# Moving the masking of a linear-attention first pass from VectorE to ScalarE and GpSimd, and some weight loads to another queue

## What was changed

In the first pass ScalarE copies the scores from PSUM to SBUF, and GpSimd masks them there in place with two affine selects a chunk. Alpha gets semaphores of its own (`la0`, `la1`), so that its transposes and the scans no longer wait for q and k. The raw weights of v and of the gate are issued by SP's queue after the loads of chunk 5, and v's first two chunks by SP's queue and not by ScalarE's. ScalarE turns raw q into its high part one chunk later. GpSimd's issues, masks and splits are interleaved anew. The woven passes keep VectorE's masking.

```diff
@@ -365,7 +365,7 @@
             def load_qka(b, c):
                 for n, src in ((LA, alpha), (LQ, q), (LK, k)):
                     sp.dma_start(ld[:, c % LX, n, :, 0:D], src[b, :, c * P:(c + 1) * P, :].rearrange("h p d -> p h d"))\
-                        .then_inc(s[f"ld{c % LX}"], 16)
+                        .then_inc(s[f"{'la' if n == LA else 'ld'}{c % LX}"], 16)
 
             def swap_q(b):
 
@@ -395,8 +395,13 @@
 
             for c in range(LX):
                 load_qka(0, c)
+            for c in range(2):
+                load_v(sp, 0, c)
             for c in range(NC):
                 ahead(0, c, True, True)
+                if c == NC - LX - 1:
+                    load_raw(sp, raw_v, wv, "raw_v")
+                    load_raw(sp, raw_v, w_gate, "raw_gate")
 
             swap_q(0)
             with sp.Fori(1, B - 1) as b:
@@ -456,16 +461,25 @@
                 src, came, _ = piece(i)
                 pool.dma_start(came, src).then_inc(s[f"{PIECES[i][0]}_in"], 16)
 
-
-            pool.wait_ge(s["ld1"], 3 * 16)
+            def masks(c):
+
+                for hf in range(2):
+                    pool.wait_ge(s["sc_there"], 2 * c + hf + 1)
+                    g.affine_select(out=am[:, :, hf, :], in_=am[:, :, hf, :], pattern=[[0, NP], [1, P]], compare_op=ALU.is_ge,
+                                    fill=0.0, base=0, channel_multiplier=-1).then_inc(s["sc_masked"], 1)
+
+
+            pool.wait_ge(s["ld1"], 2 * 16)
             load_raw(pool, raw_q, wq, "raw_q")
+            masks(0)
+            masks(1)
             load_raw(pool, raw_k, wk, "raw_k")
+            masks(2)
             pool.dma_start(raw_o, wo.rearrange("e h d -> (e h) d").rearrange("(t p) d -> p t d", p=P))\
                 .then_inc(s["raw_o"], 16)
-            load_raw(pool, raw_v, wv, "raw_v")
-            load_raw(pool, raw_v, w_gate, "raw_gate")
             pool.wait_ge(s["raw_q"], IN_RAW)
             g.tensor_scalar(raw_q, raw_q, SCALE, None, ALU.mult).then_inc(s["raw_scaled"], 1)
+            masks(3)
 
             def raw_low(n, out, raw_in):
 
@@ -474,9 +488,9 @@
                     .then_inc(s["raw_split"], 1)
 
 
-            pool.wait_ge(s["kT_done"], NC // 2)
             for i in range(len(PIECES)):
                 fetch(i)
+            masks(4)
 
             def split(i):
                 name, n = PIECES[i]
@@ -491,6 +505,7 @@
 
             pool.wait_ge(s["g_in"], 16)
             raw_low(RAW_Q, wqk_s[:, 0, :, :, :], raw_q)
+            masks(5)
             raw_low(RAW_K, wqk_s[:, 1, :, :, :], raw_k)
             raw_low(RAW_O, wo_s, raw_o)
             raw_low(RAW_V, wvg_s, raw_v)
@@ -537,6 +552,12 @@
                     if c > 0:
                         act.wait_ge(s["upd_done"], b * UPD + c)
                     copy(kn, quad(banks["keys"])).then_inc(s["kn_done"], 1)
+                elif step == "lscores" and banks is ALONE:
+                    act.wait_ge(s["sc_done"], b * NC + c + 1)
+                    if c > 0:
+                        act.wait_ge(s["y_done"], b * NC + c)
+                    for hf in range(2):
+                        copy(am[:, :, hf, :], quad(banks["scores"][hf])).then_inc(s["sc_there"], 1)
                 elif step == "y":
                     act.wait_ge(s["y_done"], b * NC + c + 1)
                     copy(xt[:, HI, :, c * P:(c + 1) * P], tiles(banks["y"])).then_inc(s["xt_hi"], 1)
@@ -604,15 +625,12 @@
                         act.wait_ge(s["down_done"], b * MLPT + m - HR + 1)
                     a.activation(hid(m)[:, HI, :], bank(B_UP[m % 2], MT), ACT.Relu).then_inc(s["hid_hi"], 1)
 
-            for c in range(2):
-                load_v(act, 0, c)
             for step, c in LINEAR_ALONE:
                 linear(step, c, 0, ALONE)
 
-                if (step, c) == ("y", 2):
+                if (step, c) == ("y", 3):
                     act.wait_ge(s["raw_scaled"], 1)
                     copy(wqk_s[:, 0, HI, :, :], raw_q).then_inc(s["raw_hi"], 1)
-                elif (step, c) == ("y", 3):
                     act.wait_ge(s["raw_k"], IN_RAW)
                     copy(wqk_s[:, 1, HI, :, :], raw_k).then_inc(s["raw_hi"], 1)
                 elif (step, c) == ("y", 4):
@@ -667,13 +685,15 @@
                     scans(c, b, banks)
                 elif step == "scale":
                     dve.wait_ge(s["scan_done"], b * NC + c + 1)
+                    if c > 0 and banks is ALONE:
+                        dve.wait_ge(s["sc_done"], b * NC + c)
                     dve.wait_ge(s["qT_done"], b * NC + c + 1)
                     vec.tensor_tensor(qs(c, banks), quad(banks["q"]), prod, ALU.mult)
                     dve.wait_ge(s["kT_done"], b * NC + c + 1)
                     vec.tensor_tensor(ks, quad(banks["k"]), inv, ALU.mult).then_inc(s["kq_done"], 1)
                     if c == 0:
                         vec.memset(state[:, :, :], 0.0).then_inc(s["state_done"], 1)
-                elif step == "lscores":
+                elif step == "lscores" and banks is WOVEN:
                     dve.wait_ge(s["sc_done"], b * NC + c + 1)
                     if c > 0:
                         dve.wait_ge(s["y_done"], b * NC + c)
@@ -856,7 +876,7 @@
 
             def linear(step, c, b, banks):
                 if step == "alpha":
-                    pe.wait_ge(s[f"ld{c % LX}"], (b * (NC // LX) + c // LX + 1) * 3 * 16)
+                    pe.wait_ge(s[f"la{c % LX}"], (b * (NC // LX) + c // LX + 1) * 16)
                     if c > 0:
                         pe.wait_ge(s["scan_done"], b * NC + c)
                     elif banks is WOVEN:
@@ -866,6 +886,7 @@
                         ins = nc.tensor.transpose(quad(banks["alpha"])[:, n, :], src, ident[:, :])
                     ins.then_inc(s["aT_done"], 1)
                 elif step == "qk":
+                    pe.wait_ge(s[f"ld{c % LX}"], (b * (NC // LX) + c // LX + 1) * 2 * 16)
                     if c > 0:
                         pe.wait_ge(s["kq_done"], b * NC + c)
                         if banks is WOVEN:
```

More of the change, by code:

```diff
@@ L309, in tiles @@
             return psum[:, n, 0:KD * P].rearrange("p (k t) -> p k t", k=KD)
-        names = """ld0 ld1 q_swapped ldv0 ldv1 ldv2 w1_in w2_in g_in out_dma x1_free pads_set consts_set raw_q raw_k raw_v raw_gate raw_o raw_scaled raw_hi raw_split
-            w_scaled w_hi w_split aT_done qT_done kT_done prod_done scan_done end_done end_kept kq_done knT_done kn_done sc_done sc_masked
+        names = """la0 la1 ld0 ld1 q_swapped ldv0 ldv1 ldv2 w1_in w2_in g_in out_dma x1_free pads_set consts_set raw_q raw_k raw_v raw_gate raw_o raw_scaled raw_hi raw_split
+            w_scaled w_hi w_split aT_done qT_done kT_done prod_done scan_done end_done end_kept kq_done knT_done kn_done sc_done sc_there sc_masked
             upd_done state_sum state_done y_done xt_hi xt_lo
```

## The program it belongs to

```python
def _attn_ref(q, k, v, alpha):                    # 4 batches, 8 heads, 768 steps, 48 wide
    for t in range(S):
        state = alpha[:, :, t, :, None] * state + np.einsum('bhd,bhe->bhde', k[:, :, t], v[:, :, t])
        y[:, :, t] = np.einsum('bhd,bhde->bhe', q[:, :, t], state)

def _moe_ref(x, w_gate, wq, wk, wv, wo):          # E = 4, hidden 64, model 384
    w = softmax over the two largest of x @ w_gate
    for e in range(E):
        a = causal softmax(scale * (x @ wq[e]) @ (x @ wk[e]).T)
        out += w[e] * (a @ (x @ wv[e]) @ wo[e])

def _moe2_ref(x, g_ln, w_ch1, w_ch2):
    return x + np.maximum(layernorm(x) * g_ln @ w_ch1, 0.0) @ w_ch2
```

## The kernel as it stood

| | |
|---|---|
| time, median of 3 runs | 810.7 us (806.9 to 811.5) |
| profiled execution, its own time | 809.55 us |
| its span | 807.6 us |
| TensorE busy | 736.5 us (91%) |
| VectorE busy | 499.1 us (62%) |
| ScalarE busy | 290.2 us (36%) |
| GpSimd busy | 105.4 us (13%) |

### Profiler output for the unedited kernel

The page is one execution under the profiler, slowest core; times in us unless marked ns, Lnnn a source line. Parts: engine busy times, 40 slices in busy tenths (PEclk is TensorE's granted clock), DMA queues, the critical chain, the costliest instruction groups (busy, mean ns, idle before and its releaser), DMA issues.

```text
span 807.6 us, 17917 instructions
## 1 busy us (share of the span) xinstructions
PE 736.5 (91%) x6512; PEld 684.3 (85%) x6512; DVE 499.1 (62%) x1325; ACT 290.2 (36%) x749; POOL 105.4 (13%) x152
## 2 busy tenths in 40 slices
PE   4779888999998989999999889899999988999994
PEld 3659778998987888899889879799889988889994
DVE  4956897356764688546676478744676568844221
ACT  1124755221121576422111367622211257732110
POOL 5962580010000000000000000001000000000000
PEclk9989999999999999999999999999999999999997
DMA  9994000005353300003455400000533030000000
GB/s 140 171 288 109 1 2 1 2 20 80 61 79 63 80 1 2 1 2 59 63 77 77 104 2 2 2 2 20 80 60 41 21 79 1 1 2 1 20 20 19
DMA packets 119680, 37.47 MB, mean 46 GB/s; under 512 B 114896, under 2 KB 114912, under 8 KB 119584
## 3 DMA queue, kind: packets, MB, share of 16 engines
q1 hardware_dynamic: 112288, 24.78, 20.3%
q0 software_dynamic: 4128, 11.03, 4.3%
q10 hardware_dynamic: 3168, 0.39, 0.5%
HBM read 25.17 MB, written 4.72 MB: 37 GB/s over the span
## 4 chain that ended last, share of the span: by engine, by line
PE 71%; DVE 11%; issue 6%; ACT 5%; POOL 4%; DMA 1%; SPq 1%; DVEq 0%; ACTq 0%; POOLq 0%
PE psum L1064 19%; PE psum L1077 18%; PE psum L957 6%; PE psum L1006 3%; PE psum L960 3%; DVE x_all L644 3%; PE psum L994 3%; PE psum L1037 3%; PE psum L896 3%; PE psum L912 2%; PE psum L876 2%; POOL raw L357 2%; DVE nm L763 2%; ACT x_all L526 1%; PE psum L924 1%
## 5 line engine op out<-in xcount | busy, mean ns | idle before, releaser
L1064 PE MATMUL psum<-qk,w 128*128 128x256 f32 x1296 | 184.3, 286 | 0.0
L1077 PE MATMUL psum<-w,qk 128*128 128x384 f32 x864 | 179.6, 344 | 0.2
L1064 PEld LDWEIGHTS psum<-qk,w 128*128 128x128 f32 x1296 | 168.5, 188 | 3.3 <-issue 1.2
L824 DVE SCALAR_TENSOR_TENSOR qk<-psum,qk 128x256 fp32r<-128x256 f32 x144 | 61.0, 424 | 146.8 <-ACT qk L605 146.4
L1077 PEld LDWEIGHTS psum<-w,qk 128*128 128x128 f32 x864 | 145.0, 188 | 4.0 <-issue 2.9
L605 ACT ACTIVATE qk<-psum 128x256 fp32r<-128x256 f32 x144 | 55.3, 384 | 230.2 <-PE psum L1064 230.2
L644 DVE TENSOR_TENSOR x_all<-psum,x_all 128x512 fp32r<-128x512 f32 (+3 forms) x152 | 75.3, 509 | 19.1 <-ACT x_all L526 17.6
L526 ACT ACTIVATE x_all<-psum 128x512 fp32r<-128x512 f32 (+3 forms) x152 | 65.8, 455 | 50.2 <-PE psum L924 25.4
L644 DVE TENSOR_TENSOR qk<-psum,qk 64x384 fp32r<-64x384 f32 (+1 forms) x88 | 48.9, 556 | 43.1 <-ACT qk L526 42.0
L567 ACT ACTIVATE fs<-psum,nm 128x640 f32<-128x640 f32 (+2 forms) x96 | 61.0, 635 | 29.1 <-DVE nm L763 28.0
L994 PE MATMUL psum<-ident,fs 128*128 128x128 f32 x336 | 55.3, 282 | 11.6 <-DVE x_all L644 6.7
(11 more groups left out here) (122 smaller groups left out, 1021.9 us busy)
## 6 DMA issues: line engine op xcount, KB each, us to landing
q_swap<-qk SPq DMA_DIRECT2D x32, 192.0 KB, 3.4
ld<-in_alpha_dram SPq DMA_DIRECT2D x24, 192.0 KB, 3.3
ld<-in_q_dram SPq DMA_DIRECT2D x24, 192.0 KB, 4.0
ld<-in_k_dram SPq DMA_DIRECT2D x24, 192.0 KB, 4.8
w_in<-in_moe_w_ch_dram POOLq DMA_DIRECT2D x6, 768.0 KB, 10.7
out_dram<-x_wide POOLq DMA_DIRECT2D x24, 192.0 KB, 2.3
ldv<-in_v_dram SPq DMA_DIRECT2D x22, 96.0 KB, 4.3
ldv<-in_v_dram SPq DMA_DIRECT2D x22, 64.0 KB, 3.7
```

Source lines behind the costliest of these rows:

```text
L824: vec.scalar_tensor_tensor(hid(m)[:, LO, :], bank(B_UP[m % 2], MT), 0.0, hid(m)[:, HI, :].bitcast(fp32), ALU.max, ALU.subtract)\
L1064: ins = mm(bank(B_UP[m % 2], MT), w1[:, wa, kt, f * P:(f + 1) * P], xnt[:, xa, kt, c0:c0 + MT], start=kt == 0 and wa == xa == HI, stop=kt ...
L1077: ins = mm(bank(B_ACC[t], DM), hid(m)[:, ha, t * P:(t + 1) * P], w2[:, wa, f, :], start=f == 0 and ha == wa == HI, stop=f == FT - 1 and wa ...
```

## Expected

It took GpSimd's issue stall as the first pass's limit, VectorE and full DMA engines close behind; gains of 3.8, 2 and about 2 us, less about 1.1 and 1, made 5.7 us less: 805 us, range 799.5 to 811.

## Timing with the edit

Slower: a run takes 0.93% more time than it did.

The changed kernel takes 816.84 us (median of 6 runs, 816.33 to 818.02) against 808.71 us (median of 6 runs, 806.9 to 811.5) of the kernel before on the same chip. The ratio is 1.0093, with a 95% interval of 1.0068 to 1.0118: slower by 8.1 us. The profiled execution took 818.02 us, the longest of the six, with a span of 816.4 us.

A forecast was written before the change was run, and what follows sets the result against it.

The forecast's parts named there:

- The start: First pass, first transposes: they wait until 8.78 us for k although they read alpha alone; freeing them gives about 2 us.
- VectorE's relief: First pass, six chunks: VectorE loses two masking products, 7.7 us; half counted, 3.8 us, because the DMA engines are full.
- The stall behind GpSimd's issues of the raw v and gate weights: First pass, 27.8 to 39.1 us: GpSimd's 11.3 us of issues delay scaling raw_q; removal gives 2 us at the last chunk.
- the three gains: First pass: about 2 us at the start, 3.8 us from VectorE's relief, 2 us for the last chunk behind the stall.
- the term for the late raw v and gate weights: First pass, ScalarE: these weights, now beside w_ch's transfers, come late and cost about 1 us.
- the longer path of the scores: Last chunk: ScalarE's two copies and GpSimd's two selects take about 1.1 us more than VectorE's 1.28 us.
- The way to the other side: First pass: masks behind GpSimd's raw_k issues, ScalarE's weight wait before last chunk's copies; both late, 815 us; slower chance 0.09.

## Looking back

### Why the prediction was wrong

The main cause of the 8.1 us is one wait on ScalarE. The raw v and gate weights went to SP's queue behind the loads of the last chunk, landed at 58.4 us, and ScalarE, whose program has this wait first, waited 8.28 us for them before it copied the last chunk's scores, ready since 50.03 us. TensorE, idle for 11.2 us meanwhile, then ran the last y and part of the first projections at half its clock (granted clock 0.50). With only that wait moved behind the last y the kernel took 806.27 us against 807.04 us of the kernel before, and the last y started at 52.33 us and not at 61.25.

The forecast was 805 us, 5.7 us less than the 810.7 us known then. Point by point:

- The start. It counted 2 us for alpha's transposes no longer waiting for k. The first transposes came at 5.04 us instead of 8.78: 3.7 us. The mechanism was right, the size too small.
- VectorE's relief. It counted 3.8 us for the masks taken off VectorE, half of their time, as it took the full DMA engines for the next limit. Nothing came of it: from the first chunk's scaled k to the fifth's the pass took 29.3 us after and 27.6 us before (start to start, 10.02 to 39.28 and 13.77 to 41.36). VectorE did get free time, 7.12 us busy in ten instead of 9.77, but another ring closed: on TensorE's queue a chunk's y stands ahead of the next chunk's q, k and scores, y waits for GpSimd's masks, and these may stand behind 6.8 us of DMA issues. For the third chunk's masks TensorE waited 2.34 us. For the first chunk's it waited 1.96 us, and the y and the transposes behind that took 1.68 and 1.90 us, where the next ones took 1.08 and 1.02 (granted clock 0.87 from 20 to 30 us): from the second chunk's scaled k to the third's it was 8.5 us instead of 6.9. VectorE now waited for TensorE's scores.
- The stall behind GpSimd's issues of the raw v and gate weights, which before held back the scaling of raw q and so ScalarE and TensorE. It counted 2 us for the last chunk without it. From the fifth chunk's scaled k to the last's it took 6.47 us after and 10.91 before: 4.4 us gained. So by the last chunk's scaled k the kernel was 6.5 us ahead (45.75 us against 52.27). That this is close to the 7.8 us that the three gains had summed to is luck: two came out larger, and the one counted highest was a loss.
- The step that failed is the term for the late raw v and gate weights, "about 1 us at ScalarE". The last chunk's scores on TensorE were 4.8 us ahead (done at 50.03 us against 54.82), its y started 4.7 us late (61.25 against 56.55): a swing of 9.5 us. With the wait moved, that y came 2.08 us after those scores instead of 11.22 (1.73 before): 9.1 us of the swing are the wait, and 0.35 the longer path of the scores, for which 1.1 us had been counted. From there the halved clock added 3.5 us: 4.57 us instead of 3.07 from that y to the projections, and 8.67 instead of 6.63 for the first of them. -4.8, +9.5 and +3.5 make +8.2 us. Of the 3.5 us only 1.1 went with the wait (with it moved, 3.57 and 8.57 us); why the clock fell there all the same is open.
- Why that term was so far off. The prediction gave no working for it. It had the price in hand: GpSimd had spent 11.3 us on these 21 issues. On SP's queue they took 13.2 us (37.65 to 50.84), and they ran beside the transfers of w_ch1 and w_ch2. With these put off, the gate weights landed 2.0 us after their last issue instead of 8.2, and ScalarE still waited 4.45 us. The page on DMA in the Trainium skill (DMA: Bandwidth & Descriptors, Queues, rings and completion order) says that a DMA engine takes the queues that have work in turn, a packet at a time; the two landing times agree with that. The kernel before had also shown what issues beside w_ch1 and w_ch2 can cost: three issues of v took 8.25 us there, from 47.25 us on.
- The way to the other side that the prediction named was the right one: ScalarE's wait for these weights ahead of the last chunk's copies, and masks behind the issues of raw k, with 815 us against 816.84 measured. A slower kernel was given a chance of 0.09.

Given the moved wait, the rest of the change is worth nothing that can be measured (ratio 0.9987, 0.9968 to 1.0007): the first projections start 3.7 us earlier than before (55.90 us against 59.62) but run slowly (8.57 us against 6.63), so the k projections start only 1.8 us earlier, 70.80 us against 72.59. ScalarE's wait of 3.23 us for the gate weights, still there, holds up nothing: its next copy starts 3.34 us after the first projection, as in the changed kernel (3.29). What would keep the clock up there was not tried.

### What to carry to other kernels

When a load moves to a later place, find the first instruction that waits for it and everything that stands behind that instruction in its engine's queue; here a wait placed ahead of work on the critical path cost all of its 8.28 us, and one step later, at 3.23 us, none. Price a row of small DMA issues by its issue time (0.6 us each here, 13.2 us for 21) plus the landing time beside whatever bulk transfer runs then. And before work is moved off a busy engine, follow the ring through the new engine with all that stands ahead on its queue: here it was the longer one (29.3 us for four chunks, not 27.6).

### What the hardware showed that was not expected

With the masks back on VectorE and w_ch1 and w_ch2 fetched from 39.35 us on, one product of VectorE with two inputs in SBUF (the state by its decay) took 4.49 us instead of 0.43: from 42.71 to 47.20 us, while GpSimd subtracted two 128x768 tiles from 43.32 to 46.90. It ended 0.3 us behind GpSimd's pair. With w_ch1 and w_ch2 fetched at 27.54 us instead, the same product took 1.40 us (56.12 to 57.52) beside the same pair (55.43 to 59.19). The Trainium skill (SBUF — State Buffer, Who interferes with whom) states that a VectorE instruction with two SBUF inputs contends with a GpSimd instruction that reads SBUF. The rows agree with that, but do not show how the product came to be held: at its usual 0.43 us it would have ended at 43.14 us, before GpSimd's first is shown to start.

The bulk load of w_ch1 and w_ch2 (4.7 MB) slowed something at each of three places: fetched at 27.54 us v's issues (13.80 us for three), at 40.5 us the gate weights (8.22 us to land), at 60.7 us the swap of q (a wait of 6.85 us). What that costs depends on who waits: fetched at 40.7 us, with ScalarE's wait for the gate weights moved behind the last y, it left the kernel at 806.27 us.
